# Attention with a decaying state, routed experts and token mixing on one core: layout of the turned x, and order of loads, sums and copies

**Profiler page.** The page is one execution under the profiler, slowest core; times in us unless marked ns, Lnnn a source line. Parts: engine busy times, 40 slices in busy tenths (PEclk is TensorE's granted clock), DMA queues, the critical chain, the costliest instruction groups (busy, mean ns, idle before and its releaser), DMA issues.

```text
span 559.1 us, 13960 instructions
## 1 busy us (share of the span) xinstructions
PE 530.0 (95%) x5924; PEld 499.0 (89%) x5924; DVE 384.8 (69%) x696; ACT 298.7 (53%) x599; POOL 131.9 (24%) x88
## 2 busy tenths in 40 slices
PE   0999999999999999999999999999999999999997
PEld 0689878999789997899988899999999999999997
DVE  2988888879788787765768868575546735474425
ACT  5759687774877548832668746243334224143311
POOL 2004046034610015300032248212211212022110
PEclk9999999999999999999999999999999999999999
DMA  8948013052210350001700000311021201320032
GB/s 283 336 155 306 7 29 83 10 193 120 62 55 4 109 205 1 2 4 44 298 2 2 1 1 1 71 50 51 1 49 37 86 1 22 64 84 1 2 84 86
DMA packets 25137, 41.96 MB, mean 75 GB/s; under 512 B 3184, under 2 KB 17776, under 8 KB 24560
## 3 DMA queue, kind: packets, MB, share of 16 engines
q1 hardware_dynamic: 25072, 41.04, 22.8%
HBM read 31.46 MB, written 4.72 MB: 65 GB/s over the span
## 4 chain that ended last, share of the span: by engine, by line
PE 71%; DVE 11%; ACT 7%; SPq 4%; issue 3%; DMA 2%; POOL 0%; DVEq 0%; POOLq 0%
PE bank L1301 16%; PE bank L1303 15%; PE bank L1302 15%; ACT prob L756 5%; PE bank L1512 5%; PE bank L1319 4%; PE bank L1449 4%; PE bank L1401 3%; SPq L443 3%; PE bank L1365 3%; PE bank L1408 2%; PE bank L1388 2%; DMA OT<-w_theta 2%; DVE gate L900 1%; DVE nmax L1146 1%
## 5 line engine op out<-in xcount | busy, mean ns | idle before, releaser
L1301 PE MATMUL bank<-wt_h,z_h 128*128 128x384 f32 x288 | 97.3, 338 | 0.4
L1303 PE MATMUL bank<-wt_h,z_l 128*128 128x384 f32 x288 | 96.7, 336 | 0.0
L1302 PE MATMUL bank<-wt_l,z_h 128*128 128x384 f32 x288 | 96.5, 335 | 0.0
L756 ACT ACTIVATE prob<-bank,nmax 128x384 f32<-128x384 f32 (+5 forms) x96 | 60.3, 638 | 20.7 <-DVE nmax L1146 20.7
L550 POOL TENSOR_TENSOR trig<-trig,x 128x768 f32<-128x768 f32 x18 | 33.3, 1852 | 144.8 <-ACT trig L662 144.8
L1146 DVE TENSOR_REDUCE nmax<-bank 128x1 f32<-128x384 f32 (+5 forms) x96 | 54.9, 616 | 10.0 <-PE bank L1455 5.3
L992 DVE TENSOR_SCALAR turns<-bank 128x384 int32<-128x384 f32 x22 | 12.2, 554 | 64.7 <-PE bank L1303 64.6
L1301 PEld LDWEIGHTS bank<-wt_h,z_h 128*128 128x128 f32 x288 | 54.0, 188 | 1.7 <-DVE z_l L977 1.4
L1303 PEld LDWEIGHTS bank<-wt_h,z_l 128*128 128x128 f32 x288 | 54.1, 188 | 0.0
L1302 PEld LDWEIGHTS bank<-wt_l,z_h 128*128 128x128 f32 x288 | 54.0, 187 | 0.0
L1512 PE MATMUL bank<-probT,Vm 128*64 128x128 f32 x672 | 42.0, 276 | 0.7 <-DVE probT L1166 0.2
(11 more groups left out here) (176 smaller groups left out, 1408.1 us busy)
## 6 DMA issues: line engine op xcount, KB each, us to landing
V<-v SPq DMA_DIRECT2D x4, 1152.0 KB, 10.6
gate<-fT SPq DMA_DIRECT2D x12, 384.0 KB, 3.2
q<-qT SPq DMA_DIRECT2D x12, 384.0 KB, 5.8
k<-kT SPq DMA_DIRECT2D x12, 384.0 KB, 6.4
wt_raw<-w_tok SPq DMA_DIRECT2D x6, 768.0 KB, 9.1
uT<-xb SPq DMA_DIRECT2D x64, 72.0 KB, 2.1
out<-uT SPq DMA_DIRECT2D x24, 192.0 KB, 1.9
gate<-fT SPq DMA_DIRECT2D x3, 512.0 KB, 5.0
```

The source lines that it names most:

```text
L756: nc.scalar.activation(prob[:, m % 2, r, at], bank[r][:, at], ACT.Exp, bias=nmax[:, m, k:k + 1], accum_out=den[:, m // 2, which, e:e + 1]) ...
L1301: nc.tensor.matmul(o, a_h, b_h, start=start, stop=False)
L1302: nc.tensor.matmul(o, a_h, b_l, start=False, stop=False)
L1303: return nc.tensor.matmul(o, a_l, b_h, start=False, stop=stop)
```

**Starting point.**

- time, median of 3 runs (lowest to highest): 560.4 us (559.73 to 562.03)
- profiled execution: its own time, span: 560.85 us, 559.1 us
- busy: PE, weight load, DVE, ACT, POOL: 530.0, 499.0, 384.8, 298.7, 131.9 us
- granted TensorE clock, mean: 1.00
- PE's longest wait, for w_theta: 14.7 us
- PE's waits in the first batch for ACT's xn and for POOL's wvg_l: 0.7 and 0.4 us
- last matmul starts, last sum on DVE starts and takes: 555.90 us, 556.27 and 0.56 us
- 16 transfers of x (72 KB each): issue of one on the sync queue, landing: 0.60 us, 2.1 us
- 24 stores of the output (192 KB each), landing: 1.9 us

**Reference program.**

```python
# 1: recurrence, f = sigmoid(f_logit)
state = f[:, :, t, :, None] * state + einsum('bhd,bhe->bhde', k[:, :, t], v[:, :, t])
y[:, :, t] = einsum('bhd,bhde->bhe', q[:, :, t], state)
# 2: experts; topk by logits = x @ w_gate, w = softmax of the picked two
a = causal_softmax(scale * (x @ wq[e]) @ (x @ wk[e]).T)
out += mask_e * w_e * (a @ (x @ wv[e]) @ wo[e])
# 3: tokens and channels
theta = x @ w_theta                     # 384 x 384
y = w_tok_r @ (x * cos(theta)) + w_tok_i @ (x * sin(theta))   # 768 x 768 each
u = x + y
return u + maximum(u @ w_ch, 0.0)
```

**Change tried.** The turned x and u, `uT`, get the layout of `xb`, so that each of the 16 transfers is one run of 2304 bytes in a partition where it was three runs of 768; each output store in turn reads two runs of 768 bytes where it read one of 1536. At a batch's end `u_lo(2)` comes ahead of `add_x(3)`, and `z_lo` of the next batch ahead of the last three `add_relu`; TensorE's first `mix` of a bank now waits for that bank's `add_relu`. In the first batch the two weights of `theta_weights` are loaded ahead of q and k, v comes in two pieces, ScalarE's exponentials and logarithms are in another order (with the third part's logarithm inside the recurrence, and an activation on a constant, `loaded`, behind it), a copy and an exponential change places twice, and GpSimd takes wvg's low half when the decay has been judged and no longer behind the last state. Every line is still computed.

```diff
@@ -288,6 +288,7 @@
         worst = s1("worst", [P, 1])
         worst_of_all = s1("worst_of_all", [P, 1])
         warm = s1("warm", [P, 1])
+        loaded = s1("loaded", [P, 1])
         steep = s1("steep", [P, 1], I32)
         slow_f, slow_k, slow_q, slow_s, slow_v, slow_y = (slow[:, n, :] for n in range(6))
 
@@ -314,7 +315,7 @@
         turns = sb("turns", [P, D], I32)
         r = sb("r", [P, 2, D])
         trig = sb("trig", [P, 2, 2, D])
-        uT = sb("uT", [P, NC, T])
+        uT = sb("uT", [P, QUARTERS, NC, NT * Q])
 
 
         blocks_ctx = ExitStack()
@@ -334,6 +335,13 @@
         def trig_of(b, s):
             return x2[:, 2 + 2 * s:4 + 2 * s, :] if early(b, s) else trig[:, s % 2, :, :]
 
+
+        def in_quarters(group):
+            return group.rearrange("p (i n) -> p i n", i=QUARTERS // 2)
+
+        def u_of(v):
+            half, c = divmod(v, NC)
+            return uT[:, half * QUARTERS // 2:(half + 1) * QUARTERS // 2, c, :]
 
         consts = sem("consts")
         decay_zero, blank, floored = sem("decay_zero"), sem("blank"), sem("floored")
@@ -343,7 +351,7 @@
         slow_floored = sem("slow_floored")
         slow_blank, slow_v_in, slow_in, slow_exp = sem("slow_blank"), sem("slow_v_in"), sem("slow_in"), sem("slow_exp")
         slow_step, slow_turn, slow_pair = sem("slow_step"), sem("slow_turn"), sem("slow_pair")
-        v_in = sem("v_in")
+        v_in, v_first = sem("v_in"), sem("v_first")
         f_in, q_in, k_in = ([sem(f"{n}{p}") for p in range(PAIRS)] for n in ("f_in", "q_in", "k_in"))
         w_in = [sem(f"w_in{i}") for i in range(7)]
         w_hi, wqk_lo, wvg_lo, late_lo = sem("w_hi"), sem("wqk_lo"), sem("wvg_lo"), sem("late_lo")
@@ -393,7 +401,11 @@
                     sp.dma_start(k[:, p, :], kT[b, :, p, :]).then_inc(k_in[p], 16)
 
             def load_v(b):
-                sp.dma_start(V[:, :, :], v[b]).then_inc(v_in, 16)
+                if b < 1:
+                    sp.dma_start(V[:, 0:2, :], v[b][:, 0:2, :]).then_inc(v_first, 16)
+                    sp.dma_start(V[:, 2:NT, :], v[b][:, 2:NT, :]).then_inc(v_in, 16)
+                else:
+                    sp.dma_start(V[:, :, :], v[b]).then_inc(v_in, 16)
 
             def load_first_gates(n):
                 sp.dma_start(gate[:, :, part(n)], fT[0, :, :, part(n)]).then_inc(f_in[n], 16)
@@ -404,9 +416,9 @@
 
             for n in range(PARTS):
                 load_first_gates(n)
-            load_first_qk(0)
             sp.dma_start(staged(W_OT, 768), woT).then_inc(w_in[3], 16)
             sp.dma_start(staged(W_TH, 1152), w_theta).then_inc(w_in[3], 16)
+            load_first_qk(0)
             load_first_qk(1)
             load_v(0)
             load_first_qk(2)
@@ -440,12 +452,10 @@
                     sp.wait_ge(out_done, it * 16 * NT)
                 for i in range(QUARTERS):
                     for j in range(QUARTERS):
-                        sp.dma_start(uT[j * Q:(j + 1) * Q, :, i * NT * Q:(i + 1) * NT * Q],
-                                     xb[i * Q:(i + 1) * Q, j, :, :]).then_inc(x_turned, 16)
+                        sp.dma_start(uT[j * Q:(j + 1) * Q, i, :, :], xb[i * Q:(i + 1) * Q, j, :, :]).then_inc(x_turned, 16)
                 for g in range(NT):
-                    c, tokens = group_of(g)
                     sp.wait_ge(y_ready, upto(it, NT, g + 1))
-                    sp.dma_start(out[it, g], uT[:, c, tokens]).then_inc(out_done, 16)
+                    sp.dma_start(in_quarters(out[it, g]), u_of(g)).then_inc(out_done, 16)
             sp.wait_ge(out_done, B * 16 * NT)
 
 
@@ -498,7 +508,7 @@
             nc.gpsimd.partition_all_reduce(warm[:, :], halfpi[:, :], P, bass.bass_isa.ReduceOp.max).then_inc(consts, 1)
             worst_over_rows(0)
             pool.wait_ge(w_hi, 3)
-            pool.wait_ge(s_ready, NT - 1)
+            pool.wait_ge(judged, 1)
             lo(wvg_l[:, :, 0:256], wv_raw, wvg_h[:, :, 0:256], wvg_lo)
             lo(wvg_l[:, :, 256:260], graw[:, :, :], wvg_h[:, :, 256:260], wvg_lo)
             pool.wait_ge(clamped, gates(1, PAIRS))
@@ -676,19 +686,26 @@
                 nc.scalar.activation(gate[:, :, part(n)], gate[:, :, part(n)], ACT.Exp).then_inc(grown, 1)
                 decay_chunks(chunks_of(n))
 
-            for n in range(PARTS):
+            def exp_first(n):
                 act.wait_ge(clamped, n + 1)
                 nc.scalar.activation(gate[:, :, part(n)], gate[:, :, part(n)], ACT.Exp, scale=-1.0).then_inc(expf, 1)
-            for n in range(PARTS):
+
+            def log_first(n):
                 act.wait_ge(expf, n + 1)
                 nc.scalar.activation(gate[:, :, part(n)], gate[:, :, part(n)], ACT.Ln, bias=1.0).then_inc(logf, 1)
+
+            exp_first(0)
+            exp_first(1)
+            log_first(0)
+            log_first(1)
+            exp_first(2)
             shrink_first(0)
             grow_first(0)
             shrink_first(1)
+            grow_first(1)
             act.wait_ge(wth_mm, 1)
             nc.scalar.copy(staged(W_OTH, 768, 2), bank[2][:, :].rearrange("p (a n) -> p a n", a=2)[:, :, 0:D]
                            ).then_inc(wth_copied, 1)
-            grow_first(1)
 
             for it in range(B):
 
@@ -701,14 +718,20 @@
                             nc.scalar.copy(kTs[:, c % 2, :].rearrange("p (a h n) -> p h a n", h=2, n=64),
                                            bank[3][:, :].rearrange("p (h a n) -> p h a n", h=2, n=64)[:, :, 0:PAIRS, :]
                                            ).then_inc(kt_copied, 1)
+                        if it < 1 and c == 0:
+                            log_first(2)
                         if it < 1 and c == 2:
                             shrink_first(2)
-                            grow_first(2)
                         if c >= 1:
                             act.wait_ge(y_done, upto(it, NT, c))
                             nc.scalar.copy(xn[:, c - 1, :], ps(out_bank(c - 1))[:, 0:D]).then_inc(x_copied, 1)
                         if it < 1:
-                            if c == 3:
+                            if c == 2:
+                                grow_first(2)
+                            elif c == 1:
+                                act.wait_ge(consts, 13)
+                                nc.scalar.activation(loaded[:, :], halfpi[:, :], ACT.Exp)
+                            elif c == 3:
                                 act.wait_ge(w_in[0], 32)
                                 hi(wqk_h[:, :, :], staged(W_QK, 1536), w_hi)
                                 act.wait_ge(w_in[1], 32)
@@ -865,7 +888,7 @@
                 for v in range(NT):
                     c, tokens = group_of(v)
                     act.wait_ge(u_done, upto(it, NT, v + 1))
-                    nc.scalar.copy(uT_h[:, c, tokens], uT[:, c, tokens]).then_inc(uth_done, 1)
+                    nc.scalar.copy(in_quarters(uT_h[:, c, tokens]), u_of(v)).then_inc(uth_done, 1)
                     if it < B - 1:
                         if v == 2:
                             keep_x2(it + 1, 0)
@@ -1232,9 +1255,8 @@
 
             def add_relu(b, v):
 
-                c, tokens = group_of(v)
                 dve.wait_ge(ch_done, upto(b, NT, v + 1))
-                nc.vector.scalar_tensor_tensor(out=uT[:, c, tokens], in0=ps(v)[:, 0:HALF], scalar=0.0, in1=uT[:, c, tokens],
+                nc.vector.scalar_tensor_tensor(out=u_of(v), in0=in_quarters(ps(v)[:, 0:HALF]), scalar=0.0, in1=u_of(v),
                                                op0=ALU.max, op1=ALU.add).then_inc(y_ready, 1)
 
             def turn_blocks(b, s):
@@ -1265,33 +1287,34 @@
 
                 def add_x(v):
 
-                    c, tokens = group_of(v)
                     dve.wait_ge(mix_done, upto(it, NT, v + 1))
                     if v == 0:
                         dve.wait_ge(x_turned, (it + 1) * 16 * QUARTERS * QUARTERS)
-                    nc.vector.tensor_tensor(uT[:, c, tokens], ps(v)[:, 0:HALF], uT[:, c, tokens], ALU.add).then_inc(u_done, 1)
+                    nc.vector.tensor_tensor(u_of(v), in_quarters(ps(v)[:, 0:HALF]), u_of(v), ALU.add).then_inc(u_done, 1)
 
                 def u_lo(v):
 
                     c, tokens = group_of(v)
                     dve.wait_ge(uth_done, upto(it, NT, v + 1))
-                    lo(uT_l[:, c, tokens], uT[:, c, tokens], uT_h[:, c, tokens], utl_done)
+                    lo(in_quarters(uT_l[:, c, tokens]), u_of(v), in_quarters(uT_h[:, c, tokens]), utl_done)
 
                 if it < B - 1:
                     fold_first(it + 1, 0)
                 add_x(0)
                 for v in range(1, NT):
+                    if v == NC:
+                        u_lo(v - 1)
                     add_x(v)
-                    u_lo(v - 1)
-                    if v == NC and it < B - 1:
+                    if v != NC:
+                        u_lo(v - 1)
+                    elif it < B - 1:
                         fold_rest(it + 1, 0)
                 u_lo(NT - 1)
                 for v in range(NT):
```

(11 more changed lines are left out.)

**Outcome.** Run time went down by 0.7%.

The changed kernel takes 556.91 us (median of 5 runs, 556.23 to 557.37), the kernel before 560.82 us in the same session (559.73 to 562.03). The ratio is 0.993, with a 95% interval of 0.9911 to 0.9948: 3.9 us less. The profiled execution took 556.91 us, with a span of 555.2 us against 559.1.

A forecast was written before the change was run, and what follows sets the result against it. TensorE was taken to bound the kernel nearly everywhere; 3.3 - 0.2 + 0.3 + 0.4 + 1.4 + 0.5 + 0.2 - 0.1 = 5.8 us less gave 554.6, forecast as 555.0 us, range 552.6 to 557.8.

The forecast's parts named there:

- the 0.4 us withheld for VectorE's chain: First batch: VectorE's scaling, masks and states take turns with TensorE and give some back, so 555.0 us instead of 554.6.
- w_theta sooner: Head: with 1.05 MB of q and k behind it, 3.1 to 3.7 us, w_theta lands near 11.2 us, not 14.66.
- The scores 3.3 us sooner: Head, TensorE: the first scores could start near 18.0 us instead of 21.35, so 3.3 us come off.
- the readiness of the scaled k: Head, VectorE: ready near 18 us instead of 20.76, with the first logarithm ahead of the third exponential.
- The third logarithm and its table load: First batch, ScalarE: added work, two table loads and the logarithm among the copies, costs perhaps 0.2 us.
- The xn copy ahead of an exponential: First batch: this order returns 0.3 us of the copy's 0.7.
- The 0.4 us for wvg_l: First batch: wvg_l returns its 0.4 us.
- z's low half sooner: Batches' ends: z's low half is ready before the mix asks, which removes 1.4 us over three ends.
- The shorter wait for x: Batches' ends: 16 transfers stay issue-bound, 0.60 us each; the new layout gives perhaps 0.2 of the 1.1 us wait.
- u's low half ahead of the next sum: Batches' ends: u_lo ahead of add_x removes some 0.5 us of the last 0.6.
- The last store: End of the kernel: the last store, in two runs per partition, costs 0.1 us.
- The way to the other side: First batch and stores: later q and k, table loads, GpSimd slowing VectorE, slower stores give about 561 us; slower: 0.02.

**Why the prediction was right: both mechanisms held, the first batch was sized 1.6 us too high.**

The forecast was 555.0 us, and its sum 5.8 us less than before; measured were 556.9 us, 3.9 less, inside its range of 552.6 to 557.8. The main cause of the gain is the head: TensorE began on the first batch's scores at 18.85 us instead of 21.35, and 2.16 us of these 2.50 were left when the last layer came to its first wait. The second is the ends of the last layer's batches, 2.21 us at the last matmul, of which the last store gave 0.42 back: 2.16 + 2.21 - 0.42 = 3.95 us of the span. For the first batch the sum had 3.8 us. The range was wide enough to hold that miss, and the 0.4 us withheld for VectorE's chain made it smaller.

**w_theta sooner: right, 2.95 us for the 3.1 to 3.7.** The bytes moved behind it, 1.05 MB, set the gain. With q and k again ahead of the two weights, the kernel took 559.3 us, w_theta was there 2.9 us later, and the last matmul started 2.0 us later.

**The scores 3.3 us sooner: too high, 2.5 were measured.** The mis-sized term is the readiness of the scaled k, put near 18 us: it was ready at 18.7, while `theta_weights` was over at 18.0. Its chain is 4.76 us of scans and two multiplies on VectorE from 11.69 us on. The second part of the gates was clamped at 7.37 us instead of 6.56, so that the first logarithm started at 10.52 us. That the estimate used the gates' old times is likely but not written in it: an estimate from the rows of before is that the first logarithm, behind two exponentials, ends 2.5 us sooner (8.40 + 1.28 + 1.06 = 10.7 us for 13.2), which brings the scaled k from 20.76 to 18.2. Part of the miss is spread: in the nine traces with this head the second clamp began at 6.7 to 7.4 us, the scaled k was ready at 18.0 to 18.7 and the scores began at 18.2 to 18.9; with the old head the scores began at 21.35 and, in another trace, at 20.87.

**The two parts of the head need each other: named, but not priced.** The load order alone, on the kernel before, gained nothing (561.4 us against 561.1): TensorE then idled 3.2 us for the scaled k. The changed kernel with ScalarE's old order took 559.3 us, after an idle gap of 3.8 us. Each half alone leaves TensorE waiting for the other's input. ScalarE's new order without the loads brought nothing at the scores either: with q and k first again they began at 20.91 us and the last matmul was 2.37 us ahead of the kernel before, with the edits of the batches' ends alone 20.87 and 2.42 (the medians, 559.3 and 560.3 us, do not show this; the new order alone on the kernel before was not run). The prediction moved both times and was right to; its sum has one term for the two, 3.3 us, and does not say that the loads alone are worth nothing.

**The rest of the first batch: forecast 0.5 us more gain, measured 0.24 us less** (2.50 at the scores, 2.26 behind the recurrence). The third logarithm and its table load, 2.3 us, stand ahead of a copy of kTs for which TensorE waits, and cost 0.45 us there, not 0.2. The shift falls by a further 0.34 us by chunk 2's transposes; 0.28 of that stands in three of the nine traces with this head and is gone by the next chunk's scores. The xn copy ahead of an exponential returned 0.9 us at its place instead of 0.3, and 0.35 of it was lost again in the last chunks. The 0.4 us for wvg_l came to nothing: GpSimd was not free for it until 5 us after the judgement was there, and with the old wait put back it began no later against its all-reduce (9.4 us behind it, 10.5 with the new one). TensorE waited 0.5 us for xT_l instead.

**The batches' ends: right in the trace, less in the median.** z's low half sooner was put at 1.4 us; with it behind the sums again the last matmul was 1.20 us later. The shorter wait for x was put at 0.2 us and gave 0.5 (from -2.16 to -2.67 us). u's low half ahead of the next sum was put at 0.5; at its place 0.4 us were gained (-3.94 to -4.37), but 0.2 came back with the order alone undone and 0.14 with the layout alone undone. That the 16 transfers stay bound by their issue was true, 0.60 us each before and 0.59 now, and still too pessimistic: from first issue to last landing they took 0.5 us less in the first batch and 0.1 to 0.4 less in the others. With all edits of the ends alone, on the kernel before, the trace gained 1.8 us, but the median only 0.9 us (560.3 against 561.2, interval 0.2 to 1.6). What the other executions lost is open.

**The last store: 0.1 us forecast, 0.4 measured.** With the last batch's stores read from whole rows they landed in 1.9 us, those in two runs in 2.3, in one and the same execution. The Trainium skill says that a descriptor moves one contiguous run (page "DMA: Bandwidth & Descriptors", section "Why a DMA increments its semaphore by 16 and not by 1"). The traces agree: with the last batch's six stores from whole rows the program moved 23489 packets instead of 24257, 768 fewer, which is one for each partition of each store. Twice the runs also took longer to issue, 0.53 us for the last store against 0.33.

**The way to the other side**, about 561 us by later q and k, table loads, a slowed VectorE and slower stores, did not come about, but parts of it exist: the 0.45 us of the table load, the 0.4 us of the store, and GpSimd's work, which can hit VectorE's state. In one execution of a variant (the third part's exponential again ahead of the copy of xn) it stretched that state from 0.56 to 2.17 us, and TensorE was 2.9 us behind with the slower clock after it, 2.2 us by the end of the batch. None of the changed kernel's five executions went over 557.4 us, but with only the layout put back one of seven took 560.6 us, at a mean granted clock of 0.994; no trace of it was kept.

A version with the new layout, but with the last batch's sums stored from whole rows and GpSimd waiting for the last state, took 556.2 us (0.9917 of before, 0.9901 to 0.9934) against the change's 556.9 (0.9911 to 0.9948). The intervals overlap; the 0.4 us of the store shows in the traces, the rest is not shown.

**What to carry to other kernels.**

Where one engine is busy without a pause behind the head, a microsecond won at the head is kept to the end, but only if every input of its next step comes sooner: ask for each what arrives second, and move both or neither. A layout that makes one transfer's runs longer makes another's shorter, and the one that counts is the last of the program, because nothing hides it; it can be written from a buffer of its own. In a queue in order, an operation that switches tables costs whoever waits for the small copy behind it, not the engine that runs it.

**What the runs showed of the hardware.**

- The granted clock fell after some idle gaps of TensorE and not after others. After 3.81 us of waiting for k it was 0.57 for the next four microseconds, after 2.22 us of waiting for the state also 0.57, and in another run it stayed at 1.00 after 3.21 us. Each of the two falls added about 1.5 us to the gap.
- The twelve matmuls of w_o times w_theta, TensorE's first work, stand 0.64 us apart at first and 0.32 us at the end, in every run. The change from one to the other came after some 5 to 9 of them, which makes this stage 5.5 to 7.0 us long with nothing edited in it. In 13 of the 14 traces the record of the granted clock begins between the two matmuls where the pace changes, and with 1.00 (at 16.18 us in the changed kernel, 20.01 us before); one trace has no such record. So a 1.00 that a stretch shows ahead of it is no reading, and twice the spacing fits the lower level, 1.2 GHz, up to there.
- VectorE and GpSimd: four clamps of VectorE took 2.21 us almost by themselves and 3.78 us beside GpSimd's subtraction; the multiply into the state took 0.56 us alone and 2.17 us beside it.
- A store of 192 KB took 1.9 us in one run of 1536 bytes per partition and 2.3 us in two of 768. A transfer of 72 KB between partitions was 2.1 us in the median either way, and only the row of 16 became shorter, by 0.1 to 0.5 us.
- After its all-reduce GpSimd began its next operation 8.6 to 10.8 us after the all-reduce's start, though that is recorded with 1.13 us and its result was in use 5.2 us after the start. What fills the time is not shown.
